# Keys of nine tiles computed earlier, split comparisons, other places for 14 products, and a four-bank turn for the first expert

**Trace summary.** One profiled execution on the slowest core, in us unless ns is written; L12 is line 12 of the kernel. 1 busy time (PEld: TensorE's weight loads), 2 busy tenths in 40 slices (PEclk: granted clock), 3 DMA queues, 4 the chain that ended last, 5 costly groups with the idle time before them and its releaser, 6 DMA issues.

```text
span 605.7 us, 13230 instructions
## 1 busy us (share of the span) xinstructions
PE 591.8 (98%) x4696; PEld 504.7 (83%) x4696; DVE 416.3 (69%) x1326; ACT 289.5 (48%) x692; POOL 321.7 (53%) x279
## 2 busy tenths in 40 slices
PE   8999999999999999999999999999999999999995
PEld 6777778999999899899878877777778889888893
DVE  4777751232256439989889998889857767767670
ACT  5999983333333332422413224243436765667640
POOL 8677753455456455545447561000088686667741
PEclk9999999999999999999999999999999999999998
DMA  7424292555654473464113151412569767886400
GB/s 245 154 92 148 87 325 68 122 108 107 184 166 139 144 197 114 140 173 143 36 48 146 54 193 40 154 53 71 225 220 384 250 237 235 304 284 237 162 27 27
DMA packets 98112, 94.52 MB, mean 156 GB/s; under 512 B 26440, under 2 KB 75880, under 8 KB 97408
## 3 DMA queue, kind: packets, MB, share of 16 engines
q1 hardware_dynamic: 95712, 86.97, 46.1%
q0 software_dynamic: 2048, 6.29, 3.2%
q10 hardware_dynamic: 288, 0.41, 0.2%
HBM read 87.27 MB, written 6.39 MB: 155 GB/s over the span
## 4 chain that ended last, share of the span: by engine, by line
PE 78%; DVE 15%; ACT 3%; issue 3%; POOL 0%; ACTq 0%; DVEq 0%; POOLq 0%
PE bank L1422 12%; PE bank L1303 11%; PE bank L1305 11%; PE bank L1304 11%; PE bank L1519 8%; PE bank L1542 5%; PE bank L1521 4%; PE bank L1243 3%; PE bank L1294 3%; PE bank L1227 3%; DVE ge L957 2%; DVE ge L959 2%; PE bank L1316 2%; ACT pe_sb L706 2%; DVE ge L975 1%
## 5 line engine op out<-in xcount | busy, mean ns | idle before, releaser
L563 POOL TENSOR_TENSOR wl_ab<-raw_ab,wh_ab 128x1024 fp32r<-128x1024 f32 x46 | 110.2, 2396 | 106.3 <-ACT wh_ab L678 106.3
L1303 PE MATMUL bank<-xh,wh_ab 128*128 128x384 f32 x384 | 130.3, 339 | 1.2 <-DVE hid L1003 1.2
L1305 PE MATMUL bank<-xh,wl_ab 128*128 128x384 f32 x384 | 128.5, 335 | 0.0
L1304 PE MATMUL bank<-xl,wh_ab 128*128 128x384 f32 x384 | 128.4, 334 | 0.0
L678 ACT ACTIVATE wh_ab<-raw_ab 128x1024 fp32r<-128x1024 f32 x46 | 48.8, 1061 | 137.1 <-PE bank L1305 124.7
L634 POOL TENSOR_TENSOR w2l<-w_raw,w2h 128x1024 fp32r<-128x1024 f32 x32 | 75.7, 2391 | 34.5 <-DVE w1l L1112 34.3
L1003 DVE TENSOR_TENSOR hid<-hid,bank 128x384 f32<-128x384 f32 x48 | 26.5, 553 | 80.9 <-ACT hid L694 80.9
L1303 PEld LDWEIGHTS bank<-xh,wh_ab 128*128 128x128 f32 x384 | 72.0, 188 | 7.6 <-issue 7.0
L1519 PE MATMUL bank<-xg,w1h 128*128 128x384 f32 x256 | 73.4, 359 | 0.2 <-DVE xg L1141 0.2
L1304 PEld LDWEIGHTS bank<-xl,wh_ab 128*128 128x128 f32 x384 | 72.1, 188 | 0.0
L1305 PEld LDWEIGHTS bank<-xh,wl_ab 128*128 128x128 f32 x384 | 72.1, 188 | 0.0
(11 more groups left out here) (163 smaller groups left out, 1205.6 us busy)
## 6 DMA issues: line engine op xcount, KB each, us to landing
w_sb<-in_moe_w_dram SPq DMA_DIRECT2D x8, 2048.0 KB, 8.2
w_raw<-in_moe_w_dram SPq DMA_DIRECT2D x32, 512.0 KB, 7.9
raw_ab<-in_moe_w_a_dram SPq DMA_DIRECT2D x48, 256.0 KB, 3.2
raw_ab<-in_moe_w_b_dram SPq DMA_DIRECT2D x48, 256.0 KB, 3.6
raw_out<-in_moe_w_out_dram SPq DMA_DIRECT2D x24, 256.0 KB, 2.6
lb<-logit_rows SPq DMA_DIRECT2D x4, 1536.0 KB, 6.5
v_sb<-in_v_dram SPq DMA_DIRECT2D x8, 384.0 KB
woT<-in_moe_w_outT_dram SPq DMA_DIRECT2D x1, 3072.0 KB, 11.4
```

Of the source, the lines that this page charges most:

```text
L563: pool.tensor_tensor(wl_ab[s % 2][:, :], raw_ab[s % 3][:, :], wh_ab[s % 2][:, :].bitcast(F32), ALU.subtract).then_inc(abl_done, 1)
L1303: pe.matmul(dst, lh, rh, start=first, stop=False)
L1304: pe.matmul(dst, lh, rl, start=False, stop=False)
L1305: return pe.matmul(dst, ll, rh, start=False, stop=last)
```

**Old kernel.**

| what | value |
|---|---|
| median of three runs | 608.34 us (608.21 to 609.28) |
| profiled execution | 607.39 us, span 605.7 us |
| TensorE (PE) busy | 591.8 us, 98% of the span |
| VectorE (DVE) busy | 416.3 us, 69% |
| ScalarE (ACT) busy | 289.5 us, 48% |
| GpSimd (POOL) busy | 321.7 us, 53% |
| chain that ended last | PE 78%, DVE 15%, ACT 3%, issue 3% |
| granted TensorE clock | 0.997 of full speed |

**Task.**

```python
def reference(q, k, v, n_sink, window, w_a, w_b, w_out, w_gate, w1, w2):
    x = windowed_attention_with_sinks(q, k, v)      # 1536 tokens x 512
    x = ((x @ w_a) * (x @ w_b)) @ w_out             # gated stage, 1536 hidden
    logits = x @ w_gate                             # 8 experts
    # all (token, expert) pairs in descending order of logit:
    # a token takes an expert if it has none yet and the expert has
    # fewer than 192 tokens
    for idx in np.argsort(-logits.flatten()):
        tok, e = idx // 8, idx % 8
        if assigned[tok] >= 0 or counts[e] >= 192:
            continue
        assigned[tok] = e
        counts[e] += 1
    for e in range(8):
        mask = assigned == e
        out[mask] = np.maximum(x[mask] @ w1[e], 0.0) @ w2[e]
    return out
```

**Modification.** The keys of tiles 0 to 2 are computed in step 25 of the gated stage, those of tiles 3 to 8 behind its last step and ahead of the copy of the last logits, those of tiles 9 to 11 behind all comparisons. A comparison is split in two instructions issued separately: `compare` against earlier chunks and `compare_own` against the token's own chunk; for the last chunk the first four `compare` go ahead of any `compare_own` and of the wait for the last broadcast of logits. The first `choose` of the rounds works on the keys alone. The number of y products ahead of the rounds goes from 211 to 197, that in a round from 30 to 32, the number behind from 12 to 11. The trial values become 192, 24, 3 and 1 apart, with three of them in the last visit. The low parts of y are made a little earlier in the counts of products, and one more pair of them falls into the rounds. `HALVED` is 0, so its branches aren't taken. The turned tokens of the first expert lie in four banks (not two), and the first slice of the first layer of each expert takes its low products in another order.

```diff
-    Y_PLACES = 12
-    Y_FIRST, Y_PER_PAIR, Y_BETWEEN = 48, (12, 13), 13
-    Y_AT_STAGE = [7, 6, 6, 11]
-    STAGES = [(256, 8), (32, 8), (4, 8), (1, 4)]
-    Y_ROUNDS = Y_FIRST + sum(Y_PER_PAIR) * TC * E // 4 + Y_BETWEEN
+    LOWS_FIRST = [(0, False), (0, True), (1, True), (1, False), (2, True), (3, True), (2, False), (3, False)]
+    Y_PLACES = 11
+    Y_PAIRS, Y_BETWEEN = [44, 6, 7] + [13, 12] * (TC * E // 4 - 2) + [13], 27
+    Y_AT_STAGE = [7, 7, 7, 11]
+    Y_AHEAD = 2
+    STAGES = [(192, 8), (24, 8), (3, 8), (1, 3)]
+    HALVED = 0
+    Y_ROUNDS = sum(Y_PAIRS) + Y_BETWEEN
...
+        def xg_place(e, kk):
+            if e == 0:
+                return (banks[4], banks[5], banks[2], banks[3])[kk], 0
+            return XG_[kk % 2], kk // 2 * CAP
...
-                    if kk >= 2:
+                    if e >= 1 and kk >= 2:
                         act.wait_ge(xg_outV, KD * e + kk - 1)
...
+            def keys_of(first, end):
+                of, n = slice(first, end), end - first
+                mine = L[:, of, :].unsqueeze(3).broadcast_to([P, n, E, E])
+                other = L[:, of, :].unsqueeze(2).broadcast_to([P, n, E, E])
+                link(dve.tensor_tensor(beats[:, of, :, :], other, mine, ALU.is_gt))
+                link(dve.tensor_tensor(ties[:, of, :, :], other, mine, ALU.is_equal))
+                link(dve.tensor_tensor(ties[:, of, :, :], ties[:, of, :, :],
+                                       lower[:, :, :].unsqueeze(1).broadcast_to([P, n, E, E]), ALU.mult))
+                link(dve.tensor_tensor(beats[:, of, :, :], beats[:, of, :, :], ties[:, of, :, :], ALU.add))
+                link(dve.tensor_reduce(worse[:, of, :], beats[:, of, :, :], AX.X, ALU.add))
+                link(dve.tensor_scalar(key[:, of, :], worse[:, of, :], -1.0, float(E), ALU.mult, ALU.add))
...
             for s in range(STEPS):
                 h_part(s)
+                if s == 2 * NF + 1:
+                    dve.wait_ge(l_in[0], 16 * TC)
+                    keys_of(0, TC)
...
+            keys_of(TC, (NC - 1) * TC)
             l_copy(NC - 1)
             dve.wait_ge(l_out, 1)
...
-            dve.wait_ge(lb_in[NC - 1], 16)
-            for e in range(E):
-                for t in range(NT - TC, NT):
-                    compare(t, e)
+            last = [(t, e) for e in range(E) for t in range(NT - TC, NT)]
+            for i, (t, e) in enumerate(last):
+                compare(t, e)
+                if i == TC:
+                    dve.wait_ge(lb_in[NC - 1], 16)
+                    for ahead in last[0:TC]:
+                        compare_own(*ahead)
+                if i >= TC:
+                    compare_own(t, e)
...
+            keys_of(NT - TC, NT)
+            choose(key)
             dve.wait_ge(ge_counted, GROUPS)
...
             for r in range(E - 1):
-                choose()
+                if r > 0:
+                    choose_again()
...
-            y_products(Y_FIRST - 15)
             groups = [(t, e) for e in range(E) for t in range(NT - TC, NT)]
             for i in range(0, len(groups), 2):
-                y_products(Y_PER_PAIR[i // 2 % 2])
+                y_products(Y_PAIRS[i // 2] - (15 if i == 0 else 0))
                 count_group(*groups[i])
                 count_group(*groups[i + 1])
             y_products(Y_BETWEEN)
...
-                    for kk in range(KD):
+                    for i, (kk, low) in enumerate(LOWS_FIRST if m == 0 else IN_TURN):
```

More of the change, by code:

```diff
@@ L63, in build @@
     ROWS = 2 * TC * E + 4 * TC * E
-    Y_PLACES = 12
-    Y_FIRST, Y_PER_PAIR, Y_BETWEEN = 48, (12, 13), 13
-    Y_AT_STAGE = [7, 6, 6, 11]
-    STAGES = [(256, 8), (32, 8), (4, 8), (1, 4)]
-    Y_ROUNDS = Y_FIRST + sum(Y_PER_PAIR) * TC * E // 4 + Y_BETWEEN
+    IN_TURN = [(kk, low) for kk in range(KD) for low in (False, True)]
+    LOWS_FIRST = [(0, False), (0, True), (1, True), (1, False), (2, True), (3, True), (2, False), (3, False)]
+    assert KD == 4
+    Y_PLACES = 11
[5 more added lines that the diff above has]
+    Y_ROUNDS = sum(Y_PAIRS) + Y_BETWEEN
     Z_ROUNDS = -(-Y_ROUNDS // (3 * TY))
@@ L121, in window_of_h @@
     def window_of_h(z):
-        return last_window(3 * TY * z + (2 if by_tile(z) else 2 * TY))
+        return last_window(3 * TY * z + (2 if by_tile(z) else 2 * TY) - Y_AHEAD)
     def window_of_out(z):
-        return min(last_window(3 * TY * z + (1 if by_tile(z) else TY)), window_of_h(z) - 1)
+        return min(last_window(3 * TY * z + (1 if by_tile(z) else TY) - Y_AHEAD), window_of_h(z) - 1)
     def keys(i):
@@ L184, in build @@
         atleast = small("atleast", [P, NT, 8, E], BF16)
+        halves = ties[:, 0:NT // 2, :, :]
         sat = small("sat", [P, 8, E], F16)
@@ L545, in _ @@
             for i, (w, m) in enumerate(STAGES):
-                pool.iota(steps16[i][:, :, :], pattern=[[w, m], [0, E]], base=0, channel_multiplier=0,
+                pool.iota(steps16[i][:, :, :], pattern=[[w, m], [0, E]], base=BIG - N if i == 0 else 0, channel_multiplier=0,
                           allow_small_or_imprecise_dtypes=True).then_inc(consts, 1)
@@ L813, in xg_high @@
                 for kk in range(KD):
-                    if kk >= 2:
+                    if e >= 1 and kk >= 2:
                         act.wait_ge(xg_outV, KD * e + kk - 1)
-                    act.activation(xg[:, kk, 0:CAP], XG_[kk % 2][:, kk // 2 * CAP:(kk // 2 + 1) * CAP],
+                    bank, at = xg_place(e, kk)
+                    act.activation(xg[:, kk, 0:CAP], bank[:, at:at + CAP],
                                    ACT.Copy).then_inc(xg_outA, 1)
@@ L972, in compare @@
                     dve.wait_ge(ge_counted, m - 3)
-                c, own = t // TC, P * (t % TC + 1)
+                c = t // TC
                 earlier = g[:, 0:C * c].rearrange("p (c t) -> p c t", c=c)
@@ L976, in compare, with compare_own @@
                                   accum_out=rank_parts[:, t, e, 0:1]).then_inc(ge_ready, 1)
-                dve.scalar_tensor_tensor(out=g[:, C * c:C * c + own], in0=lb[:, c, e, 0:own], scalar=li,
+            def compare_own(t, e):
+                m = group_of(t, e)
+                c, own = t // TC, P * (t % TC + 1)
+                dve.scalar_tensor_tensor(out=ge[m % 4][:, C * c:C * c + own], in0=lb[:, c, e, 0:own], scalar=L[:, t, e:e + 1],
                                          in1=OWN[:, C - own:C], op0=ALU.is_ge, op1=ALU.mult,
@@ L997, in compare_of_step @@
                     compare(TC * (c - 1) + k, f - F_COMPARE)
+                    compare_own(TC * (c - 1) + k, f - F_COMPARE)
             def h_part(s):
@@ L1010, in h_part, with link @@
                     compare_of_step(s, 1)
+            routes = 0
+            def link(ins):
+                nonlocal routes
+                ins.then_inc(routed, 1)
+                routes += 1
+                dve.wait_ge(routed, routes)
+            def keys_of(first, end):
[9 more added lines that the diff above has]
+                link(dve.tensor_scalar(key[:, of, :], worse[:, of, :], -1.0, float(E), ALU.mult, ALU.add))
             for s in range(STEPS):
                 h_part(s)
+                if s == 2 * NF + 1:
+                    dve.wait_ge(l_in[0], 16 * TC)
+                    keys_of(0, TC)
                 if s - 1 in GATE_AT:
@@ L1026, in _, with choose, choose_again @@
             compare_of_step(STEPS - 1, 2)
+            keys_of(TC, (NC - 1) * TC)
             l_copy(NC - 1)
             dve.wait_ge(l_out, 1)
[L1030 to L1037, removed]
             def over_t(ap):
                 return ap.unsqueeze(1).broadcast_to([P, NT] + list(ap.shape[1:]))
[L1043 to L1050, removed]
-            dve.wait_ge(lb_in[NC - 1], 16)
-            for e in range(E):
-                for t in range(NT - TC, NT):
-                    compare(t, e)
+            def choose(of):
+                link(dve.tensor_reduce(best[:, :], of[:, :, :], AX.X, ALU.max))
+                link(dve.tensor_tensor(chosen[:, :, :], of[:, :, :],
+                                       best[:, :].unsqueeze(2).broadcast_to([P, NT, E]), ALU.is_equal))
+            def choose_again():
+                link(dve.tensor_tensor(avail[:, :, :], Rn[:, :, :], over_t(cut[:, :]), ALU.is_ge))
+                link(dve.tensor_tensor(keyed[:, :, :], avail[:, :, :], key[:, :, :], ALU.mult))
+                choose(keyed)
+            last = [(t, e) for e in range(E) for t in range(NT - TC, NT)]
[7 more added lines that the diff above has]
+                    compare_own(t, e)
             dve.wait_ge(ge_ready, GROUPS)
@@ L1059, in _ @@
             link(dve.tensor_tensor(parts[:, 0:SUMMED, :], parts[:, 0:SUMMED, :], rank_more[:, :, :], ALU.add))
+            link(dve.tensor_tensor(upper[:, :, :], base_rn[:, :, :], parts[:, :, :], ALU.subtract))
+            keys_of(NT - TC, NT)
+            choose(key)
             dve.wait_ge(ge_counted, GROUPS)
[L1061 to L1073, removed]
```

(42 more changed lines are left out.)

**Effect.** New time over old: 0.9956, so close to no change.

The kernel after takes 605.28 us (604.97 to 606.02), against 608.21 us (607.68 to 609.28) for the kernel before in the same comparison: ratio 0.9956, 95% interval 0.9946 to 0.9967, 2.9 us less. The profiled execution's span went from 605.7 to 603.4 us.

A forecast was written before the change was run, and what follows sets the result against it. TensorE was taken to bound the reordered stretch, so only its idle time could be won. Terms -0.9 + 0.6 - 0.2 - 0.2 = -0.7 us gave 607.7 us, within 606.2 to 609.3.

The forecast's parts named there:

- Only idle time can be won, since all products and counts stay: In the reordered stretch, the 432 products and 28 visits stay, so only TensorE's idle time can be won.
- It has 1.2 us of it: TensorE's idle time ahead of and in the rounds, 0.11 + 1.08 us by busy time; 0.9 us taken off.
- A new wait of 0.6 us at the first pairs: Ahead of the rounds: VectorE's comparisons end near 325, TensorE arrives at 324.3 after 29 products, and waits about 0.6 us.
- One product fewer behind the counts for the places, 0.2 us: Behind the rounds: one product fewer there brings the last store of y forward by 0.2 us.
- The first expert's turn, 0.2 us: First expert's turn into four banks gives back its 0.2 us wait.
- The sum: Whole kernel: -0.9 + 0.6 - 0.2 - 0.2 = -0.7 us, giving 607.7 us.
- The other side: VectorE makes TensorE wait at first pairs and in rounds: some 1.5 us more, 609.8 us; slower by over 0.2%: 0.16.

**Why the prediction missed: right on where, wrong on how much.**

**The main cause.** TensorE had 2.8 us of idle time in the seven rounds, and the change fills 2.0 us of it. In each visit of a round TensorE does a fixed number of y products while VectorE works out the next trial values (2.2 us where one low part of y stands in between). Visits with 6 products last 1.82 us when nothing holds them up; from the second round on the second visit took 1.96 to 2.05 us, and the third of the last round, with two low parts, 2.51. 7 products last 2.05 us and cover nearly all of VectorE's work. So the stretch ahead of the rounds gets 3.43 us shorter, 3.17 us of it the 14 products, while the rounds get only 1.18 us longer. With just those 14 products moved back, everything else changed, the kernel took 606.74 us (ratio 0.9980 to before, against 0.9956 for the whole change), and 1.3 us of idle time returned in its rounds. With the same 32 products a round, but 9, 6, 6, 11 instead of 7, 7, 7, 11, it took 606.70 us (0.9982): it is the products of each visit that count, not those of the round.

**Only idle time can be won, since all products and counts stay: right.** This limited the gain as the prediction said.

**"It has 1.2 us of it": the step that failed.** The prediction took the idle time from TensorE's busy time in two windows, 0.11 + 1.08 us, and let 0.9 us be won. By busy time only 0.65 us of it (60.16 less 59.51) lay in the rounds; the second window reached behind them. The real amount in the rounds was 2.8 us, and 2.0 us were won. A product's record lasts 0.40 us while products follow every 0.23 us, so a record spreads over the wait behind it: two visits with the same work took 2.05 and 1.82 us, and the records show 0.07 us of idle time in the longer one. The starts of the counts give the true figure, and the weight loads' waits for the trial values (9.7 us before, 5.6 after) pointed the same way.

**A new wait of 0.6 us at the first pairs: wrong.** There is none; TensorE goes from 29 products (6.79 us) straight to the first pair at 324.59 us, where the prediction had it at 324.3, and VectorE is done with that pair at 324.52 us, where it had 325. For half of the tiles the prediction took half of the 6.96 us of key work, 3.5 us. They took 2.78 us, because 3.61 of the old 6.96 us were two operations that ran beside GpSimd (1.53 and 2.08 us); in their earlier place, on half the elements, they take 0.36 us each. The margin was thin all the same. With all keys computed in one block behind the last logits the kernel took 613.99 us, with the comparisons in one piece 609.81 us, and with the new placement alone 612.35 us. The early keys and the split comparisons win little by themselves (with the 14 products back, the stretch ahead of the rounds was only 0.26 us shorter than before): they let 14 products leave that stretch.

**One product fewer behind the counts for the places, 0.2 us: wrong.** There is no product fewer. `Y_PLACES` went from 12 to 11, but only 11 of the 432 products are left there in either kernel (211 and 210 stand ahead before, 197 and 224 after), and both traces show 11. From the last count of the rounds to the first expert's turn it was 13.45 us before and 13.42 after, and the chain that ended last has no product in it.

**The first expert's turn, 0.2 us: right in size.** From its start to the second expert's turn it went from 11.68 to 11.50 us, and with the old turn and old trial values back it was 11.68 again. But the wait the prediction pointed to, 0.2 us ahead of the first product, is still there; the gain lies in the products behind it.

**The sum.** Measured on the spans: +0.28 us in the stages ahead of the stretch (they ended at 315.38 us before and 315.66 after; the change moves no TensorE work there, and over all the kernels run that end lies between 315.21 and 315.77), -3.43, +1.18, -0.03, -0.18, which leaves 0.1 us of the 2.3 us. Predicted were -0.9 for the idle time, +0.6, -0.2 and -0.2. With 2.0 in place of 0.9, no new wait and nothing behind the rounds but the first expert's 0.2 us, the same sum gives -2.2 us. (The predicted sum of -0.7 us makes 607.6 us of the 608.34, not 607.7.)

**The other side.** The prediction's way to a slower kernel, VectorE late at the first pairs and in the rounds, did not come about, but its first half is real: each of the three runs that took VectorE's lead at the first pairs away, those just named, was slower than the kernel before. The price was higher than thought, as TensorE's clock fell with it.

**What stays open.** With the 14 products back, the rounds were still 0.63 us shorter than before. The old trial values cost only 0.13 us when put back, and rounds with the old values and old choosing but the low parts of y placed earlier took as long as those after (61.47 and 61.34 us), so the low parts' places are the likely reason; they weren't changed alone.

**What to carry to other kernels.**

When two engines hand work back and forth, the filler between two hand-overs has to cover the other engine's chain in every single one; a surplus in one doesn't help the next. Measure TensorE's idle time by the spacing of equal blocks in its timeline, not by its busy time. And before filler is moved out of an earlier stretch, make the engine that stretch waits for early first: the same placement was 0.7% slower than before without that, and 0.4% faster with it and the rest of the change.

**What the runs showed of the hardware.**

**VectorE operations with two inputs from SBUF last until the GpSimd operation beside them has ended.** A subtraction of 96 elements took 1.82 us in the kernel after; another of 96 elements, also with both inputs in SBUF, took 0.26 us in the kernel before, while GpSimd was idle. The idle case, then GpSimd and VectorE in the kernel after, then the same in the kernel before for the key work:

```profile
367.87 0.26 DVE L1064 TENSOR_TENSOR Rn<-upper,parts 128x96 f16<-128x96 f32 x1
...
360.85 1.85 POOL L601 TENSOR_TENSOR yhl<-hid,yhh 128x768 fp32r<-128x768 f32 x1
360.99 1.82 DVE L1105 TENSOR_TENSOR upper<-base_rn,parts 128x96 f32<-128x96 f32 x1
```

```profile
319.24 1.64 POOL L596 TENSOR_TENSOR wl_out<-raw_out,wh_out 128x512 fp32r<-128x512 f32 x1 [9.44 <-ACT wh_out L750]
...
319.75 1.53 DVE L1047 TENSOR_TENSOR ties<-ties,lower 128x768 bf16<-128x768 bf16 x1
320.83 2.15 POOL L589 TENSOR_TENSOR yhl<-hid,yhh 128x768 fp32r<-128x768 f32 x1
...
321.32 2.08 DVE L1048 TENSOR_TENSOR beats<-beats,ties 128x768 bf16<-128x768 bf16 x1
```

Each of the two long key operations ends within half a microsecond of the end of the GpSimd operation it ran beside. The same two on half the elements took 0.36 us each at 316.6 and 317.0 us, while GpSimd was idle. The Trainium skill, SBUF — State Buffer, "Who interferes with whom", says that a VectorE instruction with two SBUF inputs contends with a GpSimd instruction that reads SBUF; these rows agree.

**The clock's price of a short wait.** In the run with the new placement alone, TensorE waited 2.24 and 1.35 us at the first pairs. The granted clock went from 1.00 to 0.50 (2.4 to 1.2 GHz) at about 327.1 us, as the second wait began, and was back at 1.00 at 334 us. In the run with the keys in one block it fell during one wait of 6.24 us, at about 329.9 us, and 6 products that take 1.50 us took 2.77 us. In the run with the comparisons in one piece TensorE did nothing between the products at 323.73 and at 326.33 us but counts of one column and a wait of 1.35 us, and the clock went from 1.00 (325 to 326 us) to 0.50 (327 to 328 us). In each of the three runs that made TensorE wait there, this came on top of the wait.
